# Second layer of the kernel: w_out loaded in halves, its first four high parts on ScalarE, and the first three pairs opened on half of the contraction

### Which function is being tuned?

```python
x = attention(q, k, v, centroids)                 # 1536 tokens x 512
for e in range(8):                                # each token has one expert
    h = np.maximum(x[mask] @ w1[e], 0.0)          # 512 -> 1024
    out[mask] = gate_w[mask, None] * (h @ w2[e])  # 1024 -> 512
x = out
h = x @ w_in                                      # 512 -> 2048
P = a[0] + a[1] * h + a[2] * h**2 + a[3] * h**3
Q = 1.0 + np.abs(b[0]) * np.abs(h) + np.abs(b[1]) * h**2
return (P / (Q + 1e-06)) @ w_out                  # 2048 -> 512
```

### What was edited?

SyncE loads the first four pieces of w_out as soon as the last expert chunk's first products are done, and the other four as before, when the expert's second products are done. ScalarE makes the high parts of those first four pieces, ahead of the second half of the token cut; GpSimd makes the other four. The cut of the first 256 tokens is done in two halves along the contraction, the first of which needs only the half of the result that ScalarE copies out. TensorE opens the first three pairs with the six matmuls of each that need only that half, then does the other 18 of each. ScalarE also runs one small activation of the reciprocal square root, before the first pair.

```diff
--- before.py
+++ after.py
@@ -170,7 +170,7 @@
         max_done, exp_done, pth_done, ptl_done = (sem(n) for n in ("max_done", "exp_done", "pth_done", "ptl_done"))
         os_done, rs_done, xo_done = sem("os_done"), sem("rs_done"), sem("xo_done")
         raw_in = [[sem(f"raw_in{n}_{i}") for i in range(4)] for n in range(2)]
-        w_high, w_low = sem("w_high"), sem("w_low")
+        w_high, w_high_act, w_low = sem("w_high"), sem("w_high_act"), sem("w_low")
         tau_in, xs_scaled = sem("tau_in"), sem("xs_scaled")
         r_act, r_dve, r_pe, scaled, table_done = (sem(n) for n in ("r_act", "r_dve", "r_pe", "scaled", "table_done"))
         rows_sent, xs_in, tok_in = sem("rows_sent"), sem("xs_in"), sem("tok_in")
@@ -309,8 +309,12 @@
             load_chunk(TOK)
             used_up(E - 2)
             load_columns(0, w_in, range(8))
+
+
+            sp.wait_ge(h_ps, 4 * total)
+            load_rows(1, w_out, range(4), 0)
             used_up(E - 1)
-            load_rows(1, w_out, range(8), 0)
+            load_rows(1, w_out, range(4, 8), 0)
             sp.wait_ge(rows_sent, 32 * NT)
 
         @block.tensor
@@ -486,13 +490,14 @@
                 nc.tensor.matmul(o, wh, xl, start=False, stop=False)
                 return nc.tensor.matmul(o, wl, xh, start=False, stop=last)
 
-            def hidden(o, piece, par, xpar):
-
-                for f in range(2):
-                    for c in range(KD):
-                        m = slice(c * CH + f * P, c * CH + (f + 1) * P)
-                        last = cut_products(o[:, f * CH:(f + 1) * CH], HIGH[par][:, piece, m], LOW[par][:, piece, m],
-                                            XH[xpar][:, c, :], XL[xpar][:, c, :], c == 0, c == KD - 1)
+            every = tuple((f, c) for f in range(2) for c in range(KD))
+
+            def hidden(o, piece, par, xpar, parts=every):
+
+                for f, c in parts:
+                    m = slice(c * CH + f * P, c * CH + (f + 1) * P)
+                    last = cut_products(o[:, f * CH:(f + 1) * CH], HIGH[par][:, piece, m], LOW[par][:, piece, m],
+                                        XH[xpar][:, c, :], XL[xpar][:, c, :], c == 0, c == KD - 1)
                 return last
 
 
@@ -528,7 +533,7 @@
             def first_product(c, j, cpar, start):
                 s = PAIRS * c + j
                 if j == 0:
-                    pe.wait_ge(yl_done, c + 1)
+                    pe.wait_ge(yl_done, c + 2)
                 if start:
                     pe.wait_ge(w_low, 8 * E + j + 1)
                 if needed(s - 3):
@@ -553,17 +558,26 @@
                                             j == 0 and f == 0, j == PAIRS - 1 and f == 1)
                 last.then_inc(g4_done, 1)
 
+            def first_products():
+
+                pe.wait_ge(yl_done, 1)
+                for j in range(LAG):
+                    pe.wait_ge(w_low, 8 * E + j + 1)
+                    hidden(PS[:, j, :], j, 0, 0, every[:2])
+                pe.wait_ge(yl_done, 2)
+                for j in range(LAG):
+                    hidden(PS[:, j, :], j, 0, 0, every[2:]).then_inc(g3_done, 1)
+
             def layer_chunk(c, cpar, start=False):
                 for j in range(PAIRS):
-                    first_product(c, j, cpar, start)
+                    if not start or j >= LAG:
+                        first_product(c, j, cpar, start)
                     if j >= LAG:
                         second_product(c, j - LAG, start)
                     elif not start:
                         second_product(c - 1, PAIRS + j - LAG, False)
 
-            total, = bounds(pe, E - 1, (1,))
-            pe.wait_ge(y_act, total + 1)
-            pe.wait_ge(y_dve, total + 1)
+            first_products()
             layer_chunk(0, 0, start=True)
             layer_chunk(1, 1)
             with pe.Fori(1, NCH // 2) as cp:
@@ -733,6 +747,10 @@
                     act.wait_ge(g3_done, 8 * c - 8)
                 nc.scalar.activation(XH[cpar][:, :, :], YT[:, :, bass.ds(c * CH, CH)], ACT.Copy).then_inc(yh_done, 1)
 
+            def cut_first(n):
+
+                nc.scalar.activation(XH[0][:, 2 * n:2 * n + 2, :], YT[:, 2 * n:2 * n + 2, 0:CH], ACT.Copy).then_inc(yh_done, 1)
+
             def high(s, j):
                 act.wait_ge(gg_done, s + 1)
                 if needed(s - 3):
@@ -776,9 +794,14 @@
 
             total, = bounds(act, E - 1, (1,))
             act.wait_ge(y_act, total + 1)
+            act.wait_ge(xl_done, total + 1)
+            cut_first(0)
+            for p in range(4):
+                act.wait_ge(raw_in[1][p // 2], 32 * (E // 2) + 32)
+                nc.scalar.activation(HIGH[1][:, p, :], RAW[1][:, p, :], ACT.Copy).then_inc(w_high_act, 1)
             act.wait_ge(y_dve, total + 1)
-            act.wait_ge(xl_done, total + 1)
-            cut_results(0, 0)
+            cut_first(1)
+            nc.scalar.activation(warm[:, :], ident[:, 0:1], ACT.Abs_reciprocal_sqrt, bias=one[:, :])
             layer_chunk(0, 0, start=True)
             with act.Fori(0, NCH // 2 - 1) as cp:
                 layer_chunk(2 * cp + 1, 1)
@@ -869,7 +892,7 @@
                 nc.gpsimd.indirect_dma_start(xs_dram, bass.IndirectOffsetOnAxis(ap=pos_i[:, t:t + 1], axis=0), XO[:, t, :], None).then_inc(rows_sent, 16)
 
             for w in range(1, E + 2):
-                for p in range(8):
+                for p in range(4 if w == E + 1 else 0, 8):
                     high_piece(w, w % 2, p).then_inc(w_high, 1)
 
             def low(s, j):
@@ -994,7 +1017,10 @@
                 follows(nc.vector.tensor_copy(OE[:, :, ts], OF[:, :, ts]))
 
             def low_piece(w, par, p):
-                dve.wait_ge(w_high, 8 * w + p + 1)
+                if isinstance(w, int) and w == E + 1:
+                    dve.wait_ge((w_high_act, w_high)[p // 4], (p + 1, 8 * w + p - 3)[p // 4])
+                else:
+                    dve.wait_ge(w_high, 8 * w + p + 1)
                 nc.vector.tensor_tensor(LOW[par][:, p, :], RAW[par][:, p, :], HIGH[par][:, p, :].bitcast(F32), ALU.subtract).then_inc(w_low, 1)
 
             def steps(h0, start=False, end=False):
@@ -1167,8 +1193,14 @@
 
 
             def cut_results(c, cpar):
-                dve.wait_ge(yh_done, c + 1)
+                dve.wait_ge(yh_done, c + 2)
                 nc.vector.tensor_tensor(XL[cpar][:, :, :], YT[:, :, bass.ds(c * CH, CH)], XH[cpar][:, :, :].bitcast(F32),
+                                        ALU.subtract).then_inc(yl_done, 1)
+
+            def cut_first(n):
+
+                dve.wait_ge(yh_done, n + 1)
+                nc.vector.tensor_tensor(XL[0][:, 2 * n:2 * n + 2, :], YT[:, 2 * n:2 * n + 2, 0:CH], XH[0][:, 2 * n:2 * n + 2, :].bitcast(F32),
                                         ALU.subtract).then_inc(yl_done, 1)
 
             def results(c):
```

### What does the profiler show before the change?

The page is one execution under the profiler, slowest core; times in us unless marked ns, Lnnn a source line. Parts: engine busy times, 40 slices in busy tenths (PEclk is TensorE's granted clock), DMA queues, the critical chain, the costliest instruction groups (busy, mean ns, idle before and its releaser), DMA issues.

```text
span 818.3 us, 15459 instructions
## 1 busy us (share of the span) xinstructions
PE 751.3 (92%) x5289; PEld 698.8 (85%) x5290; DVE 608.4 (74%) x976; ACT 464.8 (57%) x878; POOL 355.0 (43%) x334
## 2 busy tenths in 40 slices
PE   7899999999999840799999999979999999999996
PEld 4899899989999740699999999979989999999995
DVE  4788888888888863356765666799987877877773
ACT  4677877777877850211222121257776776677672
POOL 3666757766566108204554243552232321322232
PEclk9899999999999975699999999999999999999999
DMA  9311112111110037225666544450000000000000
GB/s 270 80 32 30 39 29 48 29 29 38 39 48 1 1 107 280 62 95 183 211 234 234 171 168 176 158 206 1 1 26 1 14 14 2 26 0 26 0 26 26
DMA packets 67907, 64.66 MB, mean 79 GB/s; under 512 B 30872, under 2 KB 53528, under 8 KB 67872
## 3 DMA queue, kind: packets, MB, share of 16 engines
q1 hardware_dynamic: 65024, 57.29, 21.8%
q0 software_dynamic: 1920, 6.70, 2.1%
q10 hardware_dynamic: 928, 0.23, 0.1%
HBM read 56.92 MB, written 7.29 MB: 78 GB/s over the span
## 4 chain that ended last, share of the span: by engine, by line
PE 49%; issue 24%; DVE 13%; POOL 8%; ACT 3%; DMA 1%; POOLq 0%; DVEq 0%; ACTq 0%
PE PS L485 8%; PE PS L486 8%; PE PS L487 8%; PE PS L397 6%; POOL HL L878 5%; PE PS L371 3%; PE PS L372 3%; PE PS L356 3%; PE PS L357 3%; PE PS L338 3%; DVE NM L930 2%; DVE PTL L1014 2%; POOL xs_dram L869 2%; POOL out L887 1%; PE PS L380 1%
## 5 line engine op out<-in xcount | busy, mean ns | idle before, releaser
L485 PE MATMUL PS<-XH,w_high 128*128 128x256 f32 x640 | 183.3, 286 | 7.6 <-DVE XL L1171 3.6
L486 PE MATMUL PS<-XL,w_high 128*128 128x256 f32 x640 | 183.0, 286 | 0.0
L487 PE MATMUL PS<-XH,w_low 128*128 128x256 f32 x640 | 182.9, 286 | 0.0
L802 POOL TENSOR_SCALAR w_high<-w_raw 128x1024 fp32r<-128x1024 f32 x80 | 101.7, 1293 | 132.3 <-DMA w_raw<-in_moe_w 104.7
L878 POOL TENSOR_TENSOR HL<-U,HH 128x512 fp32r<-128x512 f32 x48 | 62.6, 1305 | 184.4 <-ACT HH L741 184.4
L485 PEld LDWEIGHTS PS<-XH,w_high 128*128 128x128 f32 x640 | 124.6, 195 | 10.5 <-issue 8.8
L486 PEld LDWEIGHTS PS<-XL,w_high 128*128 128x128 f32 x640 | 124.7, 195 | 1.7
L487 PEld LDWEIGHTS PS<-XH,w_low 128*128 128x128 f32 x640 | 124.6, 195 | 0.0
L1014 DVE TENSOR_TENSOR PTL<-PS,PTH 128x384 fp32r<-128x384 f32 x192 | 98.0, 551 | 35.3 <-ACT PTH L637 35.1
L998 DVE TENSOR_TENSOR w_low<-w_raw,w_high 128x1024 fp32r<-128x1024 f32 x80 | 112.9, 1441 | 9.3 <-issue 9.2
L637 ACT ACTIVATE PTH<-PS 128x384 fp32r<-128x384 f32 x192 | 84.9, 490 | 46.2 <-PE PS L397 45.4
(11 more groups left out here) (170 smaller groups left out, 1701.5 us busy)
## 6 DMA issues: line engine op xcount, KB each, us to landing
w_raw<-in_moe_w SPq DMA_DIRECT2D x64, 512.0 KB, 8.0
xs<-xs_dram SPq DMA_DIRECT2D x9, 578.0 KB, 8.1
w_raw<-in_moe_w_in SPq DMA_DIRECT2D x8, 512.0 KB, 8.1
w_raw<-in_moe_w_out SPq DMA_DIRECT2D x8, 512.0 KB, 8.1
QK<-in_q SPq DMA_DIRECT2D x16, 192.0 KB, 3.0
V<-in_v SPq DMA_DIRECT2D x16, 192.0 KB, 2.3
QK<-in_k SPq DMA_DIRECT2D x15, 192.0 KB, 3.2
xs_dram<-zeros SPq DMA_DIRECT2D x1, 578.0 KB, 3.3
```

The lines of the kernel that those rows point to most:

```text
L485: nc.tensor.matmul(o, wh, xh, start=first, stop=False)
L486: nc.tensor.matmul(o, wh, xl, start=False, stop=False)
L487: return nc.tensor.matmul(o, wl, xh, start=False, stop=last)
L802: return nc.gpsimd.tensor_scalar(HIGH[par][:, p, :], RAW[par][:, p, :], 1.0, 0.0, ALU.mult, ALU.add)
```

### How long did it take before?

| what | value |
|---|---|
| median of 3 runs | 818.55 us (818.03 to 818.58) |
| the profiled execution | 820.48 us, span 818.3 us |
| TensorE matmuls busy | 751.3 us (92%) |
| VectorE busy | 608.4 us (74%) |
| ScalarE busy | 464.8 us (57%) |
| GpSimd busy | 355.0 us (43%) |
| granted TensorE clock, mean | 0.965 of full |
| dense layer, TensorE | 535.08 us to the end |
| copy of the last expert result out of PSUM | 525.93 us ScalarE, 531.75 us VectorE |
| cut of the first 256 tokens | 532.52 us ScalarE 1.06 us, 533.61 us VectorE 1.23 us |
| matmuls of first products, 539.05 to 545.16 us | 51, so one in 0.12 us |

### Faster or slower?

Faster: a run takes 0.51% less time than it did.

The changed kernel takes 815.38 us (median of 14 runs, 813.0 to 817.88), the kernel before, run beside it, 819.54 us (median of 14, 817.72 to 821.39). The ratio is 0.9949, 95% interval 0.9939 to 0.9959, so it is about 4.2 us (3.4 to 5.0 us) faster.

The account below looks back on a forecast made before the run. TensorE was taken to bound the dense layer. The first second product 3.4 us earlier, less 1.5 us for the clock fall, gave -1.9 us: 816.6 us, range 814.9 to 817.9 us; without the fall 815.1 us.

Parts of the forecast that it names:

- TensorE bounds the layer once its first chunk is under way, so any clock lost is paid: Dense layer: TensorE nearly always busy after its first chunk starts, so the end moves with the first second product and lost clock.
- the term of +1.5 us: TensorE's clock fall moves to the new wait of some 3.6 us before the first second product, costing about 1.5 us.
- The first second product comes 3.4 us earlier: Dense layer's start on TensorE: first second product starts near 547.2 us instead of 550.59 us, 3.4 us gained.
- 18 matmuls run in the first wait: TensorE's 3.63 us wait for the token cut: first half ready before the expert ends, so 18 matmuls (2.2 us) run there.
- The clock holds at the start of the layer and falls after the new wait: TensorE's granted clock, 0.66 after the long wait before, stays up there and falls after a new wait of some 3.6 us.
- The early pieces of w_out land late and hold ScalarE up (the way to no gain): Pieces queued behind w_in land late; ScalarE's second half of the cut comes 2 us late: 818.8 us; no separate chance given.

### Why was the prediction right or wrong?

The measured time, 815.38 us, lies in the range of 814.9 to 817.9 us, and the direction was right; the size was too small. Below, a pair is one of the eight steps of a chunk of 256 tokens (a first product, the rational function, and a second product three pairs later), and a low piece is the low part of 128x1024 weights, made on VectorE. Forecast was a gain of 1.9 us; beside each other the two kernels differ by 4.2 us (3.4 to 5.0 us), and 3.1 us of it are seen in the traces in the part that the change can reach. The main cause of the outcome is that VectorE, which sets the end through the dense layer's first chunk, reaches its third pair 3.16 us sooner after it has copied the last expert result (18.74 us instead of 21.90 us); from there to the end both kernels take the same (264.72 and 264.65 us).

That the time lies so near the forecast is in part luck. The 816.6 us were counted from 818.55 us, the median of three runs; over 14 runs the kernel before took 819.54 us, and a gain of 1.9 us from there is 817.6 us. And the sum held a loss that was not paid.

- **TensorE bounds the layer once its first chunk is under way, so any clock lost is paid.** This step failed. Its first half came out as a number: the first second product moved by 3.18 us and the end, counted from the same copy, by 3.09 us. But that is because the product's start hangs on VectorE's first pair, and not because TensorE had no slack; the second half, that lost clock is paid, was wrong. In the kernel before, VectorE had no wait from the first pair to the copy of the first output, 55 us, and TensorE waited 1.62 us for that copy at the second chunk. In the changed kernel TensorE's granted clock falls behind the first second product's wait, which costs 1.6 us, just what TensorE had waited; the wait is gone. With the wait filled by idle matmuls the clock stayed at 1.00 and the kernel ended no sooner (283.74 us after the copy of the expert result, against 283.46 and 284.01 us in two profiles with the fall), and the wait of 1.6 us was back. With four low pieces of w_out replaced by shorter fills besides, VectorE was 0.34 us faster over the rest of the first chunk, and the end came 0.35 us sooner (264.35 us after the third pair, against 264.70 us). So the term of +1.5 us was right in size and does not belong in the sum. Without it the forecast is 815.1 us, a gain of 3.4 us, where the two profiles of the changed kernel show 3.1 and 2.5 us.
- **The first second product comes 3.4 us earlier.** Right: 3.18 us. The parts were forecast as 1.9 us sooner at the first pair (2.03 us measured, though VectorE's wait there did not go, it shrank from 0.64 to 0.46 us), and 1.2 and 0.3 us for GpSimd's release and less contention (1.15 us together). The second part does count for the end, but by another way than I gave: not that GpSimd makes the low part of the first activation (`HL`) sooner, but that a low piece of w_out on VectorE no longer meets GpSimd at work (2.34 us before, 1.22 us after). With the early load of half of w_out and its high parts on ScalarE alone the kernel before ended 1.47 us sooner after the copy, with TensorE starting the layer as late as ever.
- **18 matmuls run in the first wait.** Wrong: TensorE waited 1.64 us and then made all 96 without a gap. I had ScalarE's half of the result ready and did not look at VectorE's order, in which the first half of the cut stands behind the copy of the second half of the result. With whole pairs in their place the kernel ended 0.2 us sooner after the copy (283.84 against 284.01 us) and took the same time within the interval, so they brought nothing that the times show. VectorE's first pair did begin 0.8 us later then, and that a low piece met no GpSimd operation in that profile made up for it. The halved cut itself did bring its forecast part: VectorE was done with it 2.1 us after the copy began, before 3.1 us.
- **The clock holds at the start of the layer and falls after the new wait.** Right: 1.00 from 535 to 540 us where it had been 0.66, and 0.50 some 1.5 us into the first second product, after a wait of 2.56 us where 3.6 us were forecast.
- **The early pieces of w_out land late and hold ScalarE up (the way to no gain).** It did not come about: ScalarE had made the four high parts by 529.17 us, before VectorE began to copy the second half of the result at 529.84 us. The early load is what the rest stands on: with all of w_out loaded late again and its high parts on GpSimd, and the halved cut kept, TensorE waited 7.2 us for the first second product, and the kernel ended 1.3 us later after the copy than the kernel before and 3.8 us later than the changed kernel run beside it; as whole times these two are 1.0051 and 0.9989 of the kernel before, both with loop counts held to their limits, which costs an estimated 0.4%. So the gains do not add: in the profiles the early half alone is worth 1.47 us, the halved cut alone costs 1.3 us, and both together gain 3.09 us (2.54 us in a second profile).

The prediction left one part out: the small activation that brings ScalarE's table load (1.28 us) forward, out of the first pair. The trace before shows that the load had not held VectorE, so nothing was lost by it.

What stays open is the difference between the 3.1 us in the traces and the 4.2 us of the medians. The profile of the kernel before lost some 1.5 us to a lower clock at the end of the attention, which the changed kernel's did not, in code that is the same. ScalarE waited 4.49 us for the product there instead of 2.98 to 3.01 us in the other profiles. Of the eight profiles one more has this, that of the kernel before with the early load and ScalarE's high parts alone; the six without it all have the token cut in halves. With one profile of each that may be chance; whether it happens more often in one of the two kernels was not measured.

### What carries over to other kernels?

Before a clock loss or a later start of the busiest engine goes into a sum, look for the next wait of that engine downstream: if it waits there for an engine that never waits itself, the loss is taken from that wait, and the engine to be relieved is the other one. To see which engine sets the end of a stretch, measure the distance from a mark on it to the end in several kernels: the one whose distance stays the same is it. The mark has to stand behind the place where the engines part. The start of the first second product was no good for that: it is 267.7 to 267.8 us from the end in the same six of eight kernels in which VectorE's third pair is 264.7 us from it, since both follow from one chain. The next second product, behind the clock loss, tells them apart: on TensorE it is 262.0 us from the end where the clock stayed up and 260.5 us where it fell, while VectorE's mark did not move. And when work is to be put into a gap, walk down the order of every engine that must feed it: a part that is ready by its data may stand behind something that is not.

### What did the runs show of the hardware?

- TensorE's granted clock went to 0.50, 1.2 GHz, behind waits of 2.45, 2.56, 3.1 and 3.6 us and stayed at 1.00 behind waits of 1.64 and 2.27 us. But the one wait before does not decide it alone: at the end of the attention the clock fell behind a wait of 1.33 us in one profile and not behind one of 1.32 us in the other. Where it fell, it did so 0.5 us into the work behind the wait of 3.63 us and 1.5 us into it behind that of 2.56 us; in a wait of 7.2 us it fell within the wait, and the work began at 0.50. The Trainium skill, "TensorE: Matmul & The Clock Gate", section "Part 1: The HAM clock gate (the "warmup" mystery)", says that the gate has two levels only; the windows that lie wholly in a fall show 0.50, which agrees.
- A VectorE subtraction of two SBUF tensors of 128x1024 took 1.22 us alone and 2.11 or 2.34 us where a GpSimd operation was running when it began: in these rows its time is what was left of that operation and some 1.1 us more, as if it waited for the end. Where VectorE began first (539.75 us, GpSimd at 539.82 us, changed kernel), the subtraction took 1.22 us and the two GpSimd weight pieces 3.07 us instead of 2.07 us.
